# The column maximum of k for batches 1 to 3, on VectorE instead of through TensorE

### What does this kernel compute?

```python
q_s = exp(q - max(q, axis=-1));  q_s = q_s / (sum(q_s, axis=-1) + 1e-9)
k_s = exp(k - max(k, axis=2));   k_s = k_s / (sum(k_s, axis=2) + 1e-9)
kv = einsum('bhsd,bhse->bhde', k_s, v)        # per head: k_s^T v, 64 x 64
attn = einsum('bhsd,bhde->bhse', q_s, kv)
x = attn.transpose(0, 2, 1, 3).reshape(2304, 512)
x = softplus(x @ w_in) @ w_out                # 512 -> 2048 -> 512
out = elu(x @ w_in2) @ w_out2                 # 512 -> 2048 -> 512
```

### Which lines change?

For the units of batches 1 to 3 the two TensorE transposes (`k_max_transpose`, and the call of `k_max_broadcast` for these units) are gone. VectorE turns the 96 x 128 partial maxima in blocks of 32 x 32 into PSUM, takes the maximum within each block, copies the results between the three groups of 32 partitions with six narrow reductions, takes the maximum of the three, and turns that, broadcast, into the row that the subtraction reads. All of this runs on VectorE in slot `at + 2`. The units of batch 0 are as before.

```diff
--- before.py
+++ after.py
@@ -120,6 +120,9 @@
         leftT = sb("leftT", [P, PAIRS, 2, LEFT])
         kv = sb("kv", [P, PAIRS, P])
         k_max = sb("k_max", [SP, 2 * D])
+
+        k_part = k_max[:, 0:12].rearrange("p (a b) -> p a b", a=3)
+        k_top = k_max[:, 12:16]
         ident = sb("ident", [P, P])
         q_stat = sb("q_stat", [P, 2, 3, 2 * QJ])
         k_stat = sb("k_stat", [P, 4])
@@ -188,6 +191,7 @@
         consts_ready, zeroed, b_ones = sem("consts_ready"), sem("zeroed"), sem("b_ones")
         whi_done, wlo_done = sem("whi_done"), sem("wlo_done")
         kmax_done, kT_done, cmax_done = sem("kmax_done"), sem("kT_done"), sem("cmax_done")
+        kflip_done, kpart_done, kmove_done = sem("kflip_done"), sem("kpart_done"), sem("kmove_done")
         bc_done, ksub_done, kexp_done = sem("bc_done"), sem("ksub_done"), sem("kexp_done")
         prod_done, kden_done, krec_done, kv_done = sem("prod_done"), sem("kden_done"), sem("krec_done"), sem("kv_done")
         qmax_done, qsub_done, qexp_done, qsum_done = sem("qmax_done"), sem("qsub_done"), sem("qexp_done"), sem("qsum_done")
@@ -609,14 +613,37 @@
 
             def k_maximum(u):
                 dve.wait_ge(k_in[home(u)], 32 * nth(u))
-                after_all(dve, kT_done, u)
                 nc.vector.reduce_max(k_max[:].rearrange("p (h d) -> p h d", h=2),
                                      kb[home(u)].rearrange("p j h d -> p h d j"), AX.X).then_inc(kmax_done, 1)
 
             def k_maximum_whole(u):
-                dve.wait_ge(kT_done, u + 1)
-                after_all(dve, bc_done, u)
-                nc.vector.reduce_max(k_stat[:, 0:1], u_bank[0][:, 0:SP], AX.X).then_inc(cmax_done, 1)
+
+
+                n = u - PAIRS
+                dve.wait_ge(kmax_done, n + 1)
+                if n:
+                    dve.wait_ge(xT_done, copied(u - 1, 0))
+                else:
+                    dve.wait_ge(g_done, PAIRS)
+                nc.vector.transpose(max_row(u), k_max[:]).then_inc(kflip_done, 1)
+                dve.wait_ge(kflip_done, n + 1)
+                nc.vector.reduce_max(k_part[:, 0, :], max_row(u).rearrange("p (b i) -> p b i", b=4),
+                                     AX.X).then_inc(kpart_done, 1)
+                dve.wait_ge(kpart_done, n + 1)
+                for i in (1, 2):
+                    for a in range(3):
+                        other = (a + i) % 3
+                        nc.vector.reduce_max(k_part[32 * a:32 * (a + 1), i, :],
+                                             k_part[32 * other:32 * (other + 1), 0, :].rearrange("p (b o) -> p b o", o=1),
+                                             AX.X).then_inc(kmove_done, 1)
+                dve.wait_ge(kmove_done, 6 * (n + 1))
+                nc.vector.reduce_max(k_top, k_part.rearrange("p a b -> p b a"), AX.X).then_inc(cmax_done, 1)
+
+            def k_maximum_row(u):
+
+                dve.wait_ge(cmax_done, u + 1)
+                nc.vector.transpose(max_row(u).rearrange("p (b i) -> p b i", b=4),
+                                    k_top.rearrange("p (b o) -> p b o", o=1).to_broadcast([SP, 4, 32])).then_inc(bc_done, 1)
 
             def k_subtract(u):
                 dve.wait_ge(bc_done, u + 1)
@@ -745,11 +772,11 @@
                         if f == at:
                             k_maximum(u)
                             q_maximum(u)
-                        if f == at + 1:
-                            k_maximum_whole(u)
                         if f == at + 2:
                             q_sums(u)
+                            k_maximum_whole(u)
                             q_factors(u)
+                            k_maximum_row(u)
                             k_subtract(u)
                         if f == at + 3:
                             kv_normalise(u)
@@ -785,14 +812,6 @@
                     last = nc.tensor.transpose(k_turned[:, j * SP:(j + 1) * SP], kb[u][:, j].rearrange("p h d -> p (h d)"),
                                                ident[0:SP, 0:SP])
                 last.then_inc(kT_done, 1)
-
-            def k_max_transpose(u):
-                pe.wait_ge(kmax_done, u - PAIRS + 1)
-                if u > PAIRS:
-                    pe.wait_ge(xT_done, copied(u - 1, 0))
-                else:
-                    pe.wait_ge(g_done, PAIRS)
-                nc.tensor.transpose(u_bank[0][:, 0:SP], k_max[:], ident[0:SP, 0:SP]).then_inc(kT_done, 1)
 
             def k_max_broadcast(u):
                 pe.wait_ge(cmax_done, u + 1)
@@ -980,15 +999,11 @@
                     if g == 0 and f == 5:
                         x_first_last()
                     for u, at in units(g):
-                        if f == at + 2:
-                            k_max_broadcast(u)
                         if f == at + 3:
                             kv_product(u)
                     if f >= 2:
                         (down if g < TILES else down_out)(g, f - 2)
                     for u, at in units(g):
-                        if f == at + 1:
-                            k_max_transpose(u)
                         if f == at + 3:
                             q_transpose(u)
                     if g == 0 and f == 4:
```

### What does the profiler show before the change?

One profiled execution on the slowest core, in us unless ns is written; L12 is line 12 of the kernel. 1 busy time (PEld: TensorE's weight loads), 2 busy tenths in 40 slices (PEclk: granted clock), 3 DMA queues, 4 the chain that ended last, 5 costly groups with the idle time before them and its releaser, 6 DMA issues.

```text
span 859.2 us, 11129 instructions
## 1 busy us (share of the span) xinstructions
PE 849.0 (99%) x4374; PEld 727.0 (85%) x4374; DVE 325.2 (38%) x550; ACT 337.2 (39%) x610; POOL 307.9 (36%) x273
## 2 busy tenths in 40 slices
PE   8999999999999999999999999999999999999998
PEld 6787778877787779999998888888888888999996
DVE  5554565444544442223224222422242224223222
ACT  4856545343543444334666222322232223223221
POOL 4987633223233221222787422222222222222221
PEclk9999999999999999999999999999999999999999
DMA  9972101011111100001443000100010001001000
GB/s 194 278 210 54 40 1 41 20 28 34 40 40 40 41 1 1 2 1 41 132 123 99 0 1 1 50 0 1 1 50 0 1 1 50 1 0 37 1 1 37
DMA packets 68787, 36.35 MB, mean 42 GB/s; under 512 B 58241, under 2 KB 58241, under 8 KB 68737
## 3 DMA queue, kind: packets, MB, share of 16 engines
q1 hardware_dynamic: 67536, 35.14, 16.0%
q10 hardware_dynamic: 1200, 0.52, 0.2%
HBM read 30.93 MB, written 4.72 MB: 41 GB/s over the span
## 4 chain that ended last, share of the span: by engine, by line
PE 98%; DMA 0%; DVE 0%; ACT 0%; issue 0%; SPq 0%; DVEq 0%
PE h L876 30%; PE y L894 16%; PE y L911 15%; PE h L881 15%; PE y L898 8%; PE y L915 8%; PE u L841 1%; PE u L832 1%; PE u L817 1%; PE h L861 1%; PE u L861 1%; DMA xy<-in_k_dram 0%; PE y L841 0%; PE y L832 0%; PE h L777 0%; PE y L785 0%
## 5 line engine op out<-in xcount | busy, mean ns | idle before, releaser
L396 POOL TENSOR_TENSOR g_lo<-fold,g_hi 128x512 fp32r<-128x512 f32 (+1 forms) x160 | 188.9, 1181 | 487.9 <-DVE fold L710 286.1
L876 PE MATMUL h<-x_hi,w_hi 128*128 128x512 f32 (+1 forms) x464 | 171.6, 370 | 0.0
L876 PE MATMUL h<-x_hi,w_lo 128*128 128x512 f32 (+1 forms) x464 | 170.7, 368 | 0.0
L707 DVE SCALAR_TENSOR_TENSOR g_hi<-fold,h 128x512 fp32r<-128x512 f32 (+1 forms) x80 | 50.7, 634 | 268.1 <-PE y L915 234.0
L514 ACT ACTIVATE fold<-h 128x512 f32<-128x512 f32 (+1 forms) x80 | 44.4, 555 | 260.7 <-PE h L881 260.7
L881 PE MATMUL h<-x_lo,w_hi 128*128 128x512 f32 (+1 forms) x464 | 113.7, 366 | 0.0
L504 ACT ACTIVATE fold<-h 128x512 f32<-128x512 f32 (+1 forms) x78 | 43.2, 554 | 174.3 <-PE h L881 173.6
L697 DVE SCALAR_TENSOR_TENSOR g_hi<-h,fold 128x512 fp32r<-128x512 f32 (+1 forms) x78 | 49.5, 635 | 143.7 <-PE y L898 116.5
L876 PEld LDWEIGHTS h<-x_hi,w_hi 128*128 128x128 f32 x464 | 87.1, 188 | 11.6
L876 PEld LDWEIGHTS h<-x_hi,w_lo 128*128 128x128 f32 x464 | 87.1, 188 | 11.2
L881 PEld LDWEIGHTS h<-x_lo,w_hi 128*128 128x128 f32 x464 | 85.0, 188 | 10.8
(11 more groups left out here) (129 smaller groups left out, 1218.9 us busy)
## 6 DMA issues: line engine op xcount, KB each, us to landing
w_raw<-in_moe_w_in_dram SPq DMA_DIRECT2D x24, 256.0 KB, 4.0
w_raw<-in_moe_w_out_dram SPq DMA_DIRECT2D x24, 256.0 KB, 3.8
out_dram<-ubuf SPq DMA_DIRECT2D x15, 256.0 KB, 3.1
ubuf<-in_k_dram SPq DMA_DIRECT2D x20, 144.0 KB, 2.9
ubuf<-in_v_dram SPq DMA_DIRECT2D x20, 144.0 KB, 3.2
ubuf<-in_q_dram SPq DMA_DIRECT2D x20, 128.0 KB, 2.8
early<-in_moe_w_in_dram SPq DMA_DIRECT2D x8, 256.0 KB, 3.8
early<-in_moe_w_out_dram SPq DMA_DIRECT2D x8, 256.0 KB, 4.7
```

The lines of the kernel that those rows point to most:

```text
L396: nc.gpsimd.tensor_tensor(g_lo[:, n % 2, 0:t], fold[:, n % 2, 0:t], g_hi[:, n % 2, 0:t].bitcast(F32), ALU.subtract).then_inc(glo_done, 1)
L707: nc.vector.scalar_tensor_tensor(out=g_hi[:, n % 2, 0:t], in0=a, scalar=-1.0, in1=h, op0=ALU.add, op1=ALU.max).then_inc(ghi_done, 1)
L876: nc.tensor.matmul(hidden_bank(n)[:, 0:t], w(f // 4, kk)[:, f_cols(f)], x_hi[:, kk, 0:t], start=(kk == 0 and w is w_in_hi), stop=False)
```

### How long did it take before?

| | |
|---|---|
| time, median of 3 runs | 861.97 us (861.34 to 862.36) |
| the profiled execution's own time | 861.24 us |
| its span in the trace | 859.2 us |
| granted clock of TensorE, mean | 1.0 |
| TensorE (PE) busy | 849.0 us, 99% |
| VectorE (DVE) busy | 325.2 us, 38%, 550 instructions |
| ScalarE (ACT) busy | 337.2 us, 39% |
| GpSimd (POOL) busy | 307.9 us, 36% |
| chain that ended last | PE 98% of the span |

### What was predicted before the run?

The prediction took TensorE to bound the kernel where the change acts: 861.97 us less 12 x 0.30 = 3.6 us for the transpose pairs, with nothing back from VectorE's additions, gives 858.4 us, range 857.4 to 860.6 us.

### What happened to the run time?

The kernel needs nearly the same time, 0.38% less.

The changed kernel takes 858.66 us (median of 7 runs, 858.0 to 859.84) against 862.22 us before (median of 7 runs, 861.26 to 862.36). The ratio is 0.9962, with a 95% interval of 0.9953 to 0.9972: about 3.6 us less.

What follows compares the result with a forecast made beforehand.

Steps and rivals of the forecast that it cites:

- The size: On TensorE, a slot with both transposes takes 5.75 us against 5.45 without: 0.30 us per pair, 3.6 us over 12 units.
- VectorE's additions: Ten small VectorE operations ahead of the subtraction, estimated at 1.8 us, mostly falling into a 1.64 us idle gap after it.
- a bound of 0.26 us each: Upper limit per new VectorE operation, taken from the nearest profile row; 2.6 us for all ten.
- The step that was too simple: At the unit read, k's exponential still ends 0.8 us early with 2.6 us of additions, so nothing comes back to TensorE.
- the room: Time between the end of k's exponential on ScalarE and the TensorE product taking it; 0.8 us left with 2.6 us added.
- The adverse way: Dependent VectorE operations at about 0.4 us make k's exponential 0.6 us late per unit: 865.5 us; chance of slower 0.06.

### Why was the prediction right?

The forecast was 858.4 us with a range of 857.4 to 860.6; measured were 858.66 us, against 862.22 before.

A few words for what follows. A unit is a pair of heads of one batch; 12 units are worked off beside the two expert layers, which go over the tokens in tiles of 16 slots. A full slot is 24 products on TensorE: 12 for a hidden block (`hidden`) and 12 that add an earlier one to the output (`down`). In one slot VectorE finds the maximum of k and subtracts it, then ScalarE takes the exponential, and in the next slot TensorE multiplies it with v. The new chain on VectorE has ten operations, six of them moves: reductions of 32 x 4 elements that only copy results from one group of 32 partitions to another.

**The main cause.** The gain is TensorE's own time for the two transposes, on an engine that is busy for 99% of the span and is the chain of waits nearly throughout. With the two transposes put back as idle work that nobody waits for, the changed kernel took 863.46 us, which is all of the gain and 1.2 us more for a wait that came with that edit. With only the semaphore waits put back it took 858.04 us. So it was the work and not the hand-off between engines.

**The size.** The forecast took 0.30 us for each pair from two neighbouring slots and multiplied by 12: 3.6 us. The chain of waits gives 0.32 us within a tile, and 3.43 us in all for the 12 units. The sum is lower than 12 x 0.32 = 3.8 us because the pair was worth less at the first unit of each tile (0.14, 0.28 and 0.15 us, the last with 0.18 us of new wait in it). At that of tile 0 other short products stand at the same places in both kernels, and the eight products behind them are slow in both (1.85 and 1.84 us before, 1.85 and 1.90 after). So a price for one pair that was slightly low and three units that gave less partly made up for each other. The 0.30 us are more than the chain gives to the two transposes themselves, 0.08 and 0.11 us: the rest came with the eight products behind each, 1.88 and 1.85 us where 1.81 us is usual. The recorded durations, 0.25 and 0.27 us each, would have given 12 x 0.52 = 6.2 us, nearly twice too much. The Trainium skill, "TensorE: Matmul & The Clock Gate", section "Part 4: PE-mode transpose", gives about 275 ns for a transpose in one kernel, beside 390 ns for 128x128 bf16 in isolation. The recorded durations here, in float32, are close to it (246 ns for the one, 271 ns for the other), but in a full stream the pair moved the end by only 0.32 us.

**VectorE's additions.** The forecast gave the ten operations 1.8 us, at most 2.6 by a bound of 0.26 us each; they took 2.07 us: three were a little above that bound (0.31, 0.29 and 0.28 us), and the moves well below it. The subtraction, measured against TensorE's next slot, came only 1.5 us later (it starts 0.94 us before that slot, and started 2.44 us before it). The difference is a refund that the forecast had not counted. VectorE's addition of a constant to the sums of q had taken 0.84 us or more in all 12 units, and takes 0.17 us in 9 of them now that the new operations stand before it. These 0.67 us were luck.

**The step that was too simple.** The forecast read the room at one unit, and said of all twelve that with the whole bound of 2.6 us the exponential of k would still be 0.8 us early. At that unit 1.76 us were left. But at the first unit of tile 1 only 0.33 us were left, and at the first of tile 2 nothing: TensorE was held up there by 0.18 us. These units start in slot 0 of a tile, and slot 1 holds no `down` products, 2.72 us less of TensorE work to hide behind. The trace of the kernel before already had it: from the end of the exponential to the product were 2.83 us at the unit that was read, and 1.98 and 1.57 us at these two. With the six moves done twice (1.0 us more on VectorE) the kernel took 860.74 us, and TensorE waited 0.7 and 1.2 us at these two units, with 0.13 us lost at one other. With the same extra moves and these two units one slot later, it took 859.20 us and the waits were gone.

The number still held, for two reasons. The additions came to 2.07 us and not to 3.1 us. And only two units of twelve are tight: the forecast's own working for those two, from the rows of the kernel before (subtractions at 137.00 and 237.31, products at 140.76 and 240.66), makes the exponential late by 0.2 us in all with 1.8 us of additions and by 1.6 us with 2.6, so I estimate 858.6 to 860.0 us, inside the range. Without the refund of 0.67 us they would by the rooms measured have cost about 1.0 us more, again an estimate.

**The adverse way.** The forecast named small operations at 0.4 us each, a chain of 4.0 us and 865.5 us. Measured, one move takes 0.15 us and the next starts 0.18 us after it. The way itself exists: with the moves done four times (3.1 us more) the kernel took 879.48 us in its one run, with 18.9 us of waits in front of the product of k and v.

### What carries over to other kernels?

When one engine is full, a small instruction on it is worth the distance that it puts between its neighbours, and not its recorded duration (here 0.32 us for a pair that was recorded with 0.52): compare a slot that has it with one that does not. Before work is moved to an idle engine, read the room at every place where it lands, at the first slots of a tile above all, since the tightest one is the first to pay, and the usual one does not show it (here 1.76 us at the usual unit, 0.33 and 0 at two others). A change that gains can still use up the room: here 1 us more on an engine that is busy for 39% of the span would have taken 2 of the 3.6 us back.

### What did the runs show of the hardware?

A tiny VectorE operation took five times as long beside a GpSimd subtraction as without one. The first line is from VectorE's timeline of the kernel before (the addition of a constant to the sums of q), the second from GpSimd's:

```profile
159.40 0.84 DVE L661 TENSOR_SCALAR q_stat<-q_stat 128x8 f32<-128x8 f32 x1
```

```profile
158.92 1.29 POOL L396 TENSOR_TENSOR g_lo<-fold,g_hi 128x512 fp32r<-128x512 f32 x1 [4.33 <-DVE fold L700]
```

The operation on 8 elements per partition ends at 160.24, 0.03 us after GpSimd's subtraction at 160.21. In all 12 units of the kernel before it starts inside a GpSimd subtraction and ends 0.02 to 0.04 us after it. In the kernel after, GpSimd is idle from 159.54 to 160.92, and the same operation at 160.44 takes 0.17 us; so it does in all 9 units in which GpSimd is idle beside it. The new reductions and the transpose into PSUM, which ran beside GpSimd from 158.62 to 159.54, were not drawn out (0.31, 0.29 and 0.15 us). The Trainium skill, "SBUF — State Buffer", section "Who interferes with whom", states that a tensor_scalar can take the pair of ports that VectorE shares with GpSimd, that the one that comes second then blocks fully, and that a reduction never does. These rows agree with it; no run changed GpSimd's work alone, so the ports as the cause are not shown. The later place can also be the worse one: at the first unit of tile 0 the operation at 51.88 took 2.17 us in the kernel after, beside two GpSimd subtractions from 51.47 to 54.01.

The granted clock of TensorE fell once when the six moves were done four times, after TensorE had stood still for 3.3 us. It was 1.00 during the wait, 0.83 in the 3 us around TensorE's return and 0.70 in the 4 us after, then 1.00 again. Read in steps of 1 us, it was 0.50 from 256 to 258 us, which is the lower of the two levels of 1.2 and 2.4 GHz; the other means lie between the two, so part of those stretches ran at the lower one. The next unit came 1.56 us later than usual. After a wait of 2.9 us at the first unit of tile 1, in the same run, the clock stayed at 1.00.
